# Attention, routed experts and a dense layer on one core: queries and keys loaded with channels first, logits as extra columns of v, routing and gather batch by batch

### What does this kernel compute?

```python
# q, k, v: (2, 8, 768, 64); lam: (8,)
for b in range(S // block):                       # decayed linear attention, per head
    intra = einsum('bhic,bhjc->bhij', qb, kb) * Dmask
    intra = einsum('bhij,bhjd->bhid', intra, vb)
    inter = einsum('bhid,bhde->bhie', qb * lam_pow, kv_state)
    out[:, :, sl] = intra + inter
    kv_state = lam_block * kv_state + einsum('bhsd,bhse->bhde', kb * rev_pow, vb)
x = out.transpose(0, 2, 1, 3).reshape(1536, 512)

logits = x @ w_gate + modality_bias[modality_id]  # w_gate (512, 8); modality_id is 0 or 1, at random
e_idx = argmax(logits, axis=1)                    # each token goes to one expert of eight
gate_w = softmax(logits)[arange(N), e_idx]
for e in range(E):                                # w1 (8, 512, 1024), w2 (8, 1024, 512)
    mask = e_idx == e
    h = maximum(x[mask] @ w1[e], 0.0)
    out[mask] = gate_w[mask, None] * (h @ w2[e])

h = out @ w_in                                    # w_in (512, 2048), w_out (2048, 512)
return (h * clip(h + 3.0, 0.0, 6.0) / 6.0) @ w_out
```

### What does the change do?

On the host the inputs are laid out anew: `qkv_t` holds q, k and v with channels on the partitions and 384 tokens along them, `kv` holds k and v with tokens on the partitions and 8 empty columns behind each head of v; the weights are in the order in which they are loaded. The scores are fp32 products over the 64 channels of one head, without turning and without a split. Before each half-step v times `w_gate` is put into the 8 columns, so that the columns of the attention's result behind each head are its share of the logits; the turn of the result and its product are gone. The masks and decays are read from SBUF by DMAs that ScalarE issues, and k's decay is on ScalarE. Attention runs all of batch 0, then all of batch 1, unrolled. The routing of batch 0 (`choose`, `positions`, `slot_table`, `sorted_ids`) is placed in half-steps 9 to 12, its gather beside the last ones; that of batch 1 is placed in the first slot, its gathered tiles are turned in the second. An expert's tokens of batch 0 and of batch 1 are two experts to the table (16 in all), each rounded up to slots of 400 by itself; the least count of slots is 2 for each batch, as it was 4 for both. Batch 1 is sorted into a region of its own; from the third slot on, the eight column offsets are computed from two table values.

```diff
+
+    TB = S
+    v_experts = B * E
+    k_max = -(-TB // SLOT_COLUMNS)
+    n_slots = B * (k_max + E - 1)
...
+def build(nc, qkv_t, kv, lam, mod_id, w_gate, mod_bias, w1, w2, w_in, w_out, cst_in, out, B, S, H):
...
+        def turn_bank(i):
+            return i % 2 if i < 4 else 2 + i % 2
...
+            sp.dma_start(pw[:, P:P + 1], lam.rearrange("(h a) -> h a", a=1)).then_inc(s_lam, 16)
+
+            def load_qk(n):
+                sp.dma_start(qkT[:, n % 3, :, :].rearrange("p z i -> p (z i)"), qkv_t[n, :, :])\
+                  .then_inc(s_qk[n % 3], 16)
+
+            def load_kv(n):
+                sp.dma_start(kvn[:, n % 3, :, :].rearrange("p c w -> p (c w)"), kv[n, :, :])\
+                  .then_inc(s_kv[n % 3], 16)
+
+            load_qk(0)
+            load_kv(0)
+            sp.dma_start(wg[:, :, :], w_gate).then_inc(s_wg, 16)
+            load_qk(1)
+            load_kv(1)
+            load_qk(2)
+            load_kv(2)
+            sp.dma_start(mod_raw[:, :, :], mod_id).then_inc(s_mod, 16)
             sp.dma_start(biases[:, :, :], mod_bias.rearrange("m e -> (m e)").partition_broadcast(P)
                          .rearrange("p (m e) -> p m e", m=2)).then_inc(s_mod, 16)
-            with sp.Fori(1, NPAIR - 1) as pair:
-                for r in range(4):
-                    load_v(4 * pair + r, r, pair)
...
+            def load_slot(s, table):
+                e = sp.value_load(table[0:1, one(s)], min_val=0, max_val=E - 1)
...
-            load_slot(0, first_rows)
-            with sp.Fori(1, n_slot) as s:
-                load_slot(s)
...
+            def query_decay(n):
+                b, pair, m, r = place(n)
+
+                pool.wait_ge(s_qk[r], 16 * (n // 3 + 1))
+                if n >= 2:
+                    pool.wait_ge(s_o, n - 1)
+                pool.tensor_tensor(qsT[:, m, :].rearrange("p (c i) -> p c i", c=NCH),
+                                   qkT[:, r, 0, :].rearrange("p (c i) -> p c i", c=NCH),
+                                   qdec[:, pair:pair + 1, :].to_broadcast([P, NCH, P]), ALU.mult)\
                     .then_inc(s_qs, 1)
 
...
+            def gather(b, t):
+                pool.indirect_dma_start(out=srt[:, t, :], out_offset=None, in_=x_dram[b],
...
-                pool.wait_ge(s_xd[r], due(s_xd[r], 16 * NH // 4))
-            pool.wait_ge(s_ids, due(s_ids, 1))
-            for t in range(NT):
-                pool.wait_ge(s_srt[t % 4], due(s_srt[t % 4], 16 * (t // 4)))
-                pool.indirect_dma_start(out=srt[:, t, :], out_offset=None, in_=x_dram,
-                                        in_offset=bass.IndirectOffsetOnAxis(ap=ids[:, t:t + 1], axis=0))\
-                    .then_inc(s_srt[t % 4], 16)
+                pool.memset(xm[:, z, :, SLOT + TB:XM].bitcast(F32), 0.0).then_inc(s_end, 1)
+            query_decay(1)
+            pool.wait_ge(s_msk2, 16 * (H - 2 + NPAIR - 1))
+            for n in range(2, 14):
+                query_decay(n)
+
+            pool.wait_ge(s_cst, 16)
+            id_halves(0)
+            query_decay(14)
+            for r in range(3):
+                pool.wait_ge(s_xd[r], 16 * len(range(r, HB_STEPS, 3)))
+            pool.wait_ge(s_ids, 1)
+            for t in range(3):
+                gather(0, t)
+            query_decay(15)
+            for t in range(3, NTB):
+                gather(0, t)
+
+            id_halves(1)
...
+            def load_mask(h, arrived):
+
+                act.dma_start(mask[:, h, :], bass.AP(pw[:, :].tensor, h * pitch, [[pitch, 1], [1, P], [1, P]]))\
+                   .then_inc(arrived, 16)
...
+
+                act.wait_ge(s_kv[r], 16 * (n // 3 + 1))
+                if n >= 2:
+                    act.wait_ge(s_u, n - 1)
+                for hh in range(2):
+                    cols = slice(hh * DH, (hh + 1) * DH)
+                    ins = act.activation(kd[:, m, :, cols], kvn[:, r, :, cols], ACTF.Copy,
...
+                act.wait_ge(s_vp, n + 1)
+                act.activation(kvn[:, r, :, P:].rearrange("p c (h w) -> p c h w", h=2)[:, :, :, DH:VW],
+                               ps[:, BV, 0:NCH * 2 * E].rearrange("p (c h e) -> p c h e", c=NCH, h=2), ACTF.Copy)\
...
+                o = ps[:, BO, 0:NCH * VW2].rearrange("p (c h w) -> p c h w", c=NCH, h=2)
+                act.activation(xo[:, r, :, :].rearrange("p c (h d) -> p c h d", h=2), o[:, :, :, 0:DH], ACTF.Copy)
+                act.activation(lgp[:, b, m * NCH:(m + 1) * NCH, 2 * pair:2 * pair + 2, :], o[:, :, :, DH:VW], ACTF.Copy)\
+                   .then_inc(s_xo, 1)
+                act.wait_ge(s_xo, n + 1)
+                row0 = m * CW
+                act.dma_start(x_dram[b][row0:row0 + CW, pair * P:(pair + 1) * P].rearrange("(c p) d -> p c d", p=P),
+                              xo[:, r, :, :]).then_inc(s_xd[r], 16)
...
+            def exponentials(b):
...
+            def weigh(b, t):
...
+            def sorted_hi(b, t):
...
+            key_decay(0)
+            value_gates(0)
+            for t in range(NH):
+                if t == 1:
+                    act.wait_ge(s_msk2, 16 * (H - 2 + NPAIR - 1))
+                if t + 1 < NH:
+                    key_decay(t + 1)
+                    value_gates(t + 1)
+                if t >= 1:
+                    results_out(t - 1)
+                if t == 10:
+                    exponentials(0)
+            weigh(0, 0)
+            weigh(0, 1)
+            act.wait_ge(s_end, 2)
+            w_hi_part(0, 0, 0, 0)
+            results_out(NH - 1)
...
+                    if peeled == 0 and j < 2:
+                        sorted_hi(0, 4 + j)
+                    if peeled == 0 and j == 2:
+                        exponentials(1)
+                    if peeled == 1 and 2 <= j:
+                        sorted_hi(1, j - 2)
+                    if peeled == 1 and 1 <= j < 1 + NTB:
+                        weigh(1, j - 1)
+
+            slot(0, tab[0], 0)
+            slot(1, tab[0], 1)
...
+            def masked_scores(n):
+                b, pair, m, r = place(n)
...
+                dve.wait_ge(s_sco, n + 1)
...
-                                      mask[:, one(2 * pair + hh), :].to_broadcast([P, NCH, P]), ALU.mult)\
-                       .then_inc(s_am, 1)
-
...
+            def choose(b):
...
+            def positions(b):
...
+            def slot_table(b):
...
+            def sorted_ids(b):
...
+                    dve.wait_ge(s_msk2, 16 * (H - 2 + NPAIR - 1))
+                masked_scores(t)
+                states(t)
+                if t == 4:
+                    token_biases()
+                if t == 9:
+                    choose(0)
+                if t == 11:
+                    positions(0)
+                if t == 12:
+                    slot_table(0)
+                    sorted_ids(0)
+
+            w_lo_part(0, 0, 0)
             for t in range(4):
-                dve.wait_ge(s_srt[t], due(s_srt[t], 16))
-                dve.tensor_scalar(srt[:, t, :], srt[:, t, :], gate_s[:, t:t + 1], None, ALU.mult).then_inc(s_xd4, 1)
...
-                slot(s)
+                    if peeled == 0 and j < 2:
+                        sorted_lo(0, 4 + j)
+                    if peeled == 0 and j == 2:
+                        choose(1)
+                    if peeled == 0 and j == 4:
+                        positions(1)
+                    if peeled == 0 and j == 5:
+                        slot_table(1)
+                    if peeled == 0 and j == 7:
+                        sorted_ids(1)
+                    if peeled == 1 and j >= 2:
+                        sorted_lo(1, j - 2)
...
+            def scores(n):
+                b, pair, m, r = place(n)
+                pe.wait_ge(s_qk[r], 16 * (n // 3 + 1))
+                if n >= 1:
+                    pe.wait_ge(s_am, 2 * n)
+                for c in range(NCH):
+                    for hh in range(2):
+                        rows, cols = slice(hh * DH, (hh + 1) * DH), slice(c * P, (c + 1) * P)
+                        ins = pe.matmul(ps[:, BA + hh, cols], qkT[rows, r, 1, cols], qkT[rows, r, 0, cols],
                                         start=True, stop=True)
-                    ins.then_inc(s_a, 1)
-                got = n_of(-1)
-                if got is not None:
...
+            def gates_of_values(n):
...
+                for c in range(NCH):
+                    ins = pe.matmul(ps[:, BV, c * 2 * E:(c + 1) * 2 * E], qkT[:, r, 2, c * P:(c + 1) * P], wg[:, pair, :],
+                                    start=True, stop=True)
+                ins.then_inc(s_vp, 1)
+
+            def key_values(n):
+                b, pair, m, r = place(n)
...
+                for c in range(NCH - m):
+                    ins = pe.matmul(ps[:, BU, c * VW2:(c + 1) * VW2], kd[:, m, c, :], kvn[:, r, c, P:], start=True, stop=True)
+                ins.then_inc(s_u, 1)
+
+            def results(n):
...
+                for c in range(NCH):
+                    first = m == 0 and c == 0
+                    if not first:
```

(232 more changed lines are left out.)

973 lines of the change are left out of this document (384 added, 589 removed).

### What did one profiled run look like?

How to read it: one execution, slowest core, us unless ns; L and a number is a source line. 1 busy time by engine, 2 the same in 40 slices (tenths; PEclk the granted TensorE clock), 3 DMA queues, 4 the chain that set the end, 5 groups by cost and what they waited for, 6 DMA issues and landing times.

```text
span 543.3 us, 8547 instructions
## 1 busy us (share of the span) xinstructions
PE 518.1 (95%) x2826; PEld 455.5 (84%) x2827; DVE 277.9 (51%) x492; ACT 220.1 (41%) x350; POOL 64.3 (12%) x69
## 2 busy tenths in 40 slices
PE   5889999859999999999999999999999999999995
PEld 2889999637999999999988888888888888888884
DVE  5767777656546244353454454346434454445422
ACT  2435554116645344252344443345334443444331
POOL 5524333054000000000000000030000012000002
PEclk9789999868999999999999999999999999999998
DMA  4678652149832442424242224242422235220002
GB/s 116 161 167 193 154 145 58 31 125 338 295 96 100 134 136 97 154 78 154 82 149 79 77 89 144 78 155 77 131 100 77 77 108 197 81 77 0 0 0 77
DMA packets 82717, 62.34 MB, mean 115 GB/s; under 512 B 42624, under 2 KB 70792, under 8 KB 82696
## 3 DMA queue, kind: packets, MB, share of 16 engines
q1 hardware_dynamic: 74376, 52.64, 31.9%
q0 software_dynamic: 1920, 6.29, 3.2%
q10 hardware_dynamic: 6400, 3.15, 2.0%
HBM read 55.76 MB, written 6.30 MB: 114 GB/s over the span
## 4 chain that ended last, share of the span: by engine, by line
PE 88%; DVE 3%; DMA 3%; SPq 3%; issue 1%; POOL 1%; ACT 0%; POOLq 0%; DVEq 0%
PE ps L1100 12%; PE ps L1102 12%; PE ps L1101 12%; PE ps L1069 12%; PE ps L1071 12%; PE ps L1070 12%; PE ps L996 3%; PE ps L970 3%; PE ps L959 2%; SPq L299 2%; PE ps L992 2%; PE ps L1015 2%; DMA w_raw<-in_moe_w 1%; PE ps L978 1%; DVE pw L639 1%
## 5 line engine op out<-in xcount | busy, mean ns | idle before, releaser
L843 DVE TENSOR_TENSOR w_lo<-w_raw,w_hi 128x1024 fp32r<-128x1024 f32 x80 | 94.7, 1222 | 66.2 <-ACT w_hi L539 66.0
L1069 PE MATMUL ps<-x_hi,w_hi 128*128 (+1 forms) x320 | 119.9, 375 | 1.3 <-issue 0.7
L1071 PE MATMUL ps<-x_hi,w_lo 128*128 (+1 forms) x320 | 119.6, 374 | 0.0
L1070 PE MATMUL ps<-x_lo,w_hi 128*128 (+1 forms) x320 | 119.5, 373 | 0.0
L539 ACT ACTIVATE w_hi<-w_raw 128x1024 fp32r<-128x1024 f32 x80 | 80.6, 1052 | 55.0 <-PE ps L1102 50.8
L913 DVE SCALAR_TENSOR_TENSOR gated<-relu,ps 128x512 f32<-128x512 f32 x48 | 33.0, 687 | 101.3 <-ACT relu L600 100.4
L600 ACT ACTIVATE relu<-ps,half 128x512 f32<-128x512 f32 x48 | 33.0, 688 | 117.7 <-PE ps L1071 117.7
L1100 PE MATMUL ps<-w_hi,h_hi 128*128 128x512 f32 x192 | 75.6, 394 | 0.0
L1102 PE MATMUL ps<-w_hi,h_lo 128*128 128x512 f32 x192 | 75.4, 393 | 0.0
L1101 PE MATMUL ps<-w_lo,h_hi 128*128 128x512 f32 x192 | 74.9, 390 | 0.0
L1069 PEld LDWEIGHTS ps<-x_hi,w_hi 128*128 128x128 f32 x320 | 60.1, 188 | 10.0 <-issue 1.2
(11 more groups left out here) (147 smaller groups left out, 662.7 us busy)
## 6 DMA issues: line engine op xcount, KB each, us to landing
w_raw<-in_moe_w SPq DMA_DIRECT2D x32, 512.0 KB, 4.7
w_raw<-in_moe_w_in SPq DMA_DIRECT2D x24, 512.0 KB, 3.2
w_raw<-in_moe_w_out SPq DMA_DIRECT2D x24, 512.0 KB, 5.1
q_in<-in_q SPq DMA_DIRECT2D x32, 96.0 KB, 2.6
k_in<-in_k SPq DMA_DIRECT2D x32, 96.0 KB, 2.5
v_in<-in_v SPq DMA_DIRECT2D x32, 96.0 KB, 2.5
x_scratch<-xo ACTq DMA_DIRECT2D x16, 192.0 KB, 2.7
cst<-in_cst SPq DMA_DIRECT2D x1, 404.0 KB, 3.4
```

The costliest lines, as they stand in the source:

```text
L843: dve.tensor_tensor(w_lo[:, p % 2, part, :], w_raw[:, p % 4, part, :], w_hi[:, p % 2, part, :].bitcast(F32), ALU.subtract).then_inc(s_wlo, 1)
L1069: pe.matmul(bank_out, sh_, mh_, start=(z == 0), stop=False)
L1070: pe.matmul(bank_out, sh_, ml_, start=False, stop=False)
L1071: ins = pe.matmul(bank_out, sl_, mh_, start=False, stop=(z == len(pairs) - 1))
```

### How long did it take before?

| what | value |
|---|---|
| time, median of 3 runs | 544.75 us (542.64 to 546.86) |
| the profiled execution | 545.17 us, its span 543.3 us |
| busy: TensorE, VectorE, ScalarE, GpSimd | 518.1, 277.9, 220.1, 64.3 us |
| granted TensorE clock, 14 to 28, 28 to 42, 42 to 98 us | 0.77, 0.88, 1.00 |
| TensorE busy and clock, 98 to 112 us | 9.37 of 14 us, 0.78 |
| TensorE busy and clock, 112 to 126 us | 10.89 of 14 us, 0.62 |
| VectorE busy, 56 to 70 us (attention) | 10.34 of 14 us |
| VectorE busy, 154 to 168 us (first slot) | 7.74 of 14 us |
| loads of expert weights | 32 of 512 KB, eight to a slot |
| loads of dense weights | 48 of 512 KB |

### Did it help?

The edit cost 1.8% of the run time.

| | before | after |
|---|---|---|
| time, median | 544.3 us (542.64 to 546.86, 4 runs) | 561.41 us (553.97 to 568.04, 4 runs) |
| the profiled execution, its span | 545.17, 543.3 us | 557.53, 555.7 us |
| mean granted TensorE clock of it | 0.971 | 0.933 |
| busy: TensorE, VectorE, ScalarE, GpSimd | 518.1, 277.9, 220.1, 64.3 us | 517.3, 260.2, 202.6, 51.8 us |
| DMA packets, bytes | 82717, 62.34 MB | 26736, 69.24 MB |

The changed kernel is slower: its time is 1.0184 times that of the kernel before (95% interval 1.0135 to 1.0233). Ratios leave out the slowest runs of a kernel (of the changed one 565.3 and 568.04 us), while medians and ranges are of all runs, by which the changed kernel is 3.1% slower.

A forecast was written before the change was run, and what follows sets the result against it. TensorE was taken to bound the kernel where the change acts, except a latency chain between attention and the first slot; 544.75 less 33 (first slot earlier) plus 5 given back is about 516 us, range 504 to 548.

The forecast's parts named there:

- The steady stretch should begin near 16 us: At the start of attention: with fewer loads to issue, steady half-steps were to begin near 16 us.
- The sum: Over attention: a half-step falls from 5.1 to about 4.4 us, and sixteen take some 70 us.
- Routing beside attention: In half-steps 9 to 12: routing placed on VectorE exceeds its slack and stalls TensorE by some 8 us.
- Fewer loads to issue: At the start of attention: the reason given for the steady stretch beginning near 16 us.
- The gap: From attention to the first slot's second product: 133.87 - 103.39 = 30.5 us before, for routing, gather, weights and first tiles.
- the length of a half-step at full clock: In attention: a half-step falls from 5.1 to about 4.4 us.
- the six scores: In each half-step: six added fp32 scores at 0.22 us each, 1.3 us.
- the wider products of k and v: In each half-step: 16 more columns on the wide products cost 0.1 to 0.2 us.
- the gap that stays behind attention: Between attention and the first slot: 6 us stay, since most of batch 0's routing work is done by then.
- what the slots give back: In the slots: 4 us lost in the first, where VectorE also routes batch 1, and 1 us for computed offsets.
- the count of slots: In the expert part: four slots again, 32 weight loads, eight to a slot, as a condition of the forecast.
- The strongest way to the other side: Rounding by batch: over 400 tokens for one expert adds a fifth slot, 34.7 us, time near 550 us; chance about one in four.

### Why was the prediction wrong?

Forecast were 516 us, 504 to 548; measured was a median of 561.41, and a ratio of 1.0184 (1.0135 to 1.0233) to the kernel before. The main cause is in the start. The twelve loads of masks and decays, which the change reads from one or two partitions of SBUF each, held ScalarE until 31 us, and TensorE stood idle for 18 us. With them read from DRAM, and nothing else of the change touched, the profiled span fell from 555.7 to 540.3 us and the ratio to before from 1.0184 to 0.9932 (0.9877 to 0.9987). That one difference takes away the whole loss. It does not bring the gain that was forecast: the median was 543.6 us, and the other 28 us down to the forecast are in the points below, as far as they were found.

- **"The steady stretch should begin near 16 us" failed.** The forecast drew the start of steady attention from the fewer loads to issue, and had no term for the masks and decays being read from SBUF. ScalarE's queue was in the twelve loads of 64 KB from 3.9 to 31.0 us; they took up to 4.4 us each, the last three 2.7 to 3.0, and while they were alone some 25 GB/s moved. From DRAM each was issued in 0.4 to 0.7 us, and the first key decay came at 16.4 us. The Trainium skill's page "SBUF — State Buffer", section "Door 1: The DMA port swizzle", has it that partitions 0 to 3 share one port, measured at 27.6 GB/s. The trace agrees, with some 25 GB/s while these loads were alone, each from one or two neighbouring partitions of 0 to 7; a table spread over more partitions was not run.
- **The sum had no term for the clock.** All half-steps (the 16 equal parts of attention) were priced at full clock. The granted clock was 0.50 from 20 to 60 us, after TensorE had stood idle from 14 to 32 us, and again from 104 to 120 us, after pauses of 0.7 and 1.9 us around half-step 12. Half-steps took 7.5 to 8.5 us there against 4.0 to 4.8 at full clock: half-steps 1 to 4 took 29.4 us and not 17.6, half-steps 13 and 14 took 16.1 and not 8.8, together 19 us. That the first stretch follows from the idle time was tested: with the wait filled by 84 matmuls of zeros in place of 6, the clock stayed at 1.00 to 34 us, half-steps 1 to 4 took 22.05 us, and the median fell to 551.1 us. With routing of batch 0 taken out of the half-steps the second stretch was gone. The Trainium skill's page "TensorE: Matmul & The Clock Gate", section "What's actually happening", has two settings of the clock, half and full. The trace agrees: away from a change its stretches of 4 us are at 0.50 or 1.00.
- **Routing beside attention was under-priced.** Forecast were 8 us of stalls. Taking it out of the half-steps brought the last result forward by 10.5 us (from 127.5 to 117.0), the second stretch of half clock included. Half-step 12 alone took 8.1 us.
- **"Fewer loads to issue" was beside the point.** There are fewer loads, but k and v are now loaded in two layouts: 984 KB to a half-step where it was 576. The DMA engines were busy for 0.87 of 64 to 96 us, before for 0.67 of 64 to 80. ScalarE waited 37 us in all for k and v. Cutting the loads to a third, on top of masks from DRAM, took half of that wait away (37.4 to 20.0 us), but by itself it did not lower the median (547.3 against 543.6 us), so this is shown as a wait and not as a cost of its own.
- **The gap was measured to the wrong end.** The 30.5 us from the last logits to "the first slot" ran to 133.87 us, which is the end of a pause inside the slot. Its first product stands at 127.57 us in the trace of before. So 6.3 us were counted as gain that were never there.
- **Right were** the length of a half-step at full clock (forecast 4.4 us; from 64.22 to 95.00 us seven took 30.8, 4.4 each, before 5.1; its parts were off against each other: the six scores took 0.87 us for 1.3, the wider products of k and v 0.3 us more than before for 0.1 to 0.2, and the short waits in these half-steps were in no term), the gap that stays behind attention (forecast 6 us; 127.49 to 133.81 us is 6.3), what the slots give back (forecast 5 us, measured 6.2, of which some 2 us are 14 products at half clock, 0.33 us each for 0.18, which the forecast did not count, so this is in part luck), and the count of slots: 32 loads of expert weights, so four again. The strongest way to the other side, a fifth slot, did not happen; the kernel was slower by another way.

Attention so lost 27.6 us (its last result at 127.5 against 99.9 us), routing beside it won 21.3 of them back at the first slot, and the slots lost 6.2: 12.4 us in the span. With masks from DRAM, loads cut to a third and both waits filled with matmuls of zeros the kernel took 528.7 us (it leaves out most of k and v, so its attention is another). That is 13 us over the forecast, of which the wrong end of the gap is 6.3; a last stretch at half clock (80 to 96 us, 0.57) stands in it too.

Open: how much of the half clock the full loads cause, and why the clock fell where it did from run to run. The time of one and the same kernel moved by up to 23 us between runs together with its mean granted clock (with masks from DRAM and a third of the loads: 533.2 us at 0.955 to 556.0 at 0.917), and the runs with full and with cut loads overlap; one execution of each kernel was traced, so in the others it is not seen where the clock fell. A fourth buffer for the loads was not tried.

### What carries over to other kernels?

Before a load is moved from DRAM to SBUF, look on how many partitions the source lies: 64 KB from two partitions held the queue for 2.7 to 3.0 us here, and the engine that issues it as well. Do not let an engine that stands in the first compute chain issue loads whose speed you have not seen. A pause of TensorE in a sum can need a second term for what follows it at half clock; here that term (19 us in two stretches) was as large as the longest pause (18 us).

### What did the runs show of the hardware?

- Pauses of TensorE and the clock: half clock followed 18.2 us of idle time, and in other runs pauses of 1.5, 1.8 and 2.6 us; after a pause of 1.3 us in the kernel with routing behind attention the clock stayed at 1.00.
- Twelve loads of 64 KB each, 512 B to a row, from one or two partitions of SBUF: 27 us on the issuing queue. The same from DRAM: 7 us from first to last beside the same kind of traffic, after 5 us in which the table was stored there.
- A fp32 score product over 64 channels and 128 columns took 0.87 / 6 = 0.15 us at full clock, where 0.22 had been forecast from products over 128 channels. Two of them, of the two halves of the partitions, stand next to each other; that they ran side by side was not tested.
- The time of the changed kernel times its mean granted clock was nearly constant over its runs: 520 and 518 us, at 557.53 us with 0.933 and at 568.04 with 0.912. The kernel before does not show it (546.8 us at 0.978, 545.29 at 0.966); why is not shown.
